# The last slices and the store of a fused FFT and two-layer MLP kernel, in another order

**Profile.** The page is one execution under the profiler, slowest core; times in us unless marked ns, Lnnn a source line. Parts: engine busy times, 40 slices in busy tenths (PEclk is TensorE's granted clock), DMA queues, the critical chain, the costliest instruction groups (busy, mean ns, idle before and its releaser), DMA issues.

```text
span 975.6 us, 12207 instructions
## 1 busy us (share of the span) xinstructions
PE 957.6 (98%) x4450; PEld 798.1 (82%) x4450; DVE 793.1 (81%) x891; ACT 625.1 (64%) x816; POOL 169.9 (17%) x184
## 2 busy tenths in 40 slices
PE   7989999999999999999999999999999999999997
PEld 7868888888888888887888888888888888888886
DVE  6489897887887997889798888878879878887765
ACT  3378887887887787777665555555555555555453
POOL 3478231322321551027000000000000000000000
PEclk9999999999999999999999999999999999999999
DMA  9511120210212346231310110011011011000101
GB/s 245 148 42 36 63 79 1 98 43 29 70 44 98 130 151 243 92 119 44 108 38 1 44 43 1 1 44 44 1 44 43 1 39 44 1 1 1 43 1 44
DMA packets 11704, 57.57 MB, mean 59 GB/s; under 512 B 1706, under 2 KB 2666, under 8 KB 8060
## 3 DMA queue, kind: packets, MB, share of 16 engines
q1 hardware_dynamic: 7628, 30.80, 9.4%
q0 software_dynamic: 4016, 25.99, 7.3%
HBM read 32.75 MB, written 24.01 MB: 58 GB/s over the span
## 4 chain that ended last, share of the span: by engine, by line
PE 58%; DVE 2%; issue 1%; ACT 0%; DVEq 0%; ACTq 0%
PE ACC L604 9%; PE ACC L605 9%; PE ACC L606 9%; PE PQ L556 8%; PE PQ L557 8%; PE PQ L558 8%; PE ACC L574 2%; PE ACC L575 2%; PE ACC L579 2%; DVE Gl L884 1%; DVE G L861 1%; PE PQ L537 0%; PE PQ L538 0%; PE PQ L539 0%; PE PQ L543 0%
## 5 line engine op out<-in xcount | busy, mean ns | idle before, releaser
L574 PE MATMUL ACC<-Gh,W 128*128 128x512 f32 x372 | 144.9, 389 | 2.4 <-DVE Gl L884 2.3
L884 DVE SCALAR_TENSOR_TENSOR Gl<-G,Gh 128x1024 fp32r<-128x1024 f32 (+1 forms) x96 | 122.5, 1276 | 27.1 <-ACT Gh L709 26.3
L575 PE MATMUL ACC<-Gl,W 128*128 128x512 f32 x372 | 143.7, 386 | 0.0
L886 DVE TENSOR_TENSOR Gl<-G,Gh 128x1024 fp32r<-128x1024 f32 (+1 forms) x96 | 115.2, 1200 | 17.7 <-ACT Gh L711 17.3
L604 PE MATMUL ACC<-Gh,W 128*128 128x512 f32 x324 | 124.8, 385 | 2.1 <-DVE Gl L886 2.1
L861 DVE SCALAR_TENSOR_TENSOR G<-H,G 128x1024 f32<-128x1024 f32 (+1 forms) x96 | 125.8, 1311 | 1.0 <-ACT G L730 1.0
L711 ACT ACTIVATE Gh<-G 128x1024 fp32r<-128x1024 f32 (+1 forms) x96 | 100.3, 1045 | 39.9 <-DVE G L876 34.7
L606 PE MATMUL ACC<-Gh,W 128*128 128x512 f32 x324 | 124.5, 384 | 0.0
L605 PE MATMUL ACC<-Gl,W 128*128 128x512 f32 x324 | 124.5, 384 | 0.0
L876 DVE SCALAR_TENSOR_TENSOR G<-H,G 128x1024 f32<-128x1024 f32 (+1 forms) x96 | 115.5, 1204 | 3.3
L579 PE MATMUL ACC<-Gh,W 128*128 128x512 f32 x372 | 113.4, 386 | 0.0
(11 more groups left out here) (112 smaller groups left out, 1801.8 us busy)
## 6 DMA issues: line engine op xcount, KB each, us to landing
w_scratch<-stage POOLq DMA_DIRECT2D x4, 1792.0 KB, 7.2
xr<-in_x SPq DMA_DIRECT2D x16, 384.0 KB, 12.5
raw<-in_w POOLq DMA_DIRECT2D x24, 256.0 KB, 4.4
W3a<-w_scratch POOLq DMA_DIRECT2D x3, 1792.0 KB, 11.0
y_scratch<-y_st SPq DMA_DIRECT2D x5, 1024.0 KB, 3.9
y_in<-y_scratch SPq DMA_DIRECT2D x5, 1024.0 KB, 4.8
out_y<-y_st SPq DMA_DIRECT2D x5, 1024.0 KB, 3.9
w_scratch<-stage POOLq DMA_DIRECT2D x4, 1024.0 KB, 4.9
```

The source lines that it names most:

```text
L574: mm(o, W2[:, f, 0, sl], Gh[:, j, c:c + w], start=f == 0, stop=False)
L575: mm(o, W2[:, f, 0, sl], Gl[:, j, c:c + w], start=False, stop=False)
L884: stt(Gl[:, j, 0:n], G[:, j, 0:n], bias, f32(Gh[:, j, 0:n]), ALU.add, ALU.subtract).then_inc(lo_ready, 1)
```

**Timings so far.**

- time, median of 3 runs: 978.06 us (978.02 to 979.47)
- the profiled execution's own time: 977.41 us
- its span in the profile: 975.6 us
- TensorE matmuls busy: 957.6 us (98%)
- VectorE busy: 793.1 us (81%)
- ScalarE busy: 625.1 us (64%)
- granted TensorE clock: 1.0

**Computes.**

```
X = fft over seq, then over dim, real part           # x: 2 x 3008 x 256
h1 = X @ w_in1;  g1 = elu(h1)                        # 6016 tokens, 256 -> 2048
y1 = g1 @ w_out1                                     # 2048 -> 256
h2 = y1 @ w_in2
g2 = maximum(h2, 0) + alpha * minimum(h2, 0)         # alpha: one value for each of 2048
out = g2 @ w_out2                                    # fp32
```

**Patch.** It acts on the last pair and what follows it. The last product of that pair (product 2) is issued ahead of the two quarters `down(b, 1)` and `down(b, 2)`. The slope of slice 191 is made by two ScalarE passes (Relu of -H, then a copy scaled by alpha) with one VectorE pass that joins them, where it was two VectorE passes. The remainders Gl of slices 190 and 191 are written in two pieces by sign, each with its own signal, and `down` of these slices takes the two plus quarters first, then the two minus quarters. The result of the last tile is stored by four transfers, plus before minus, each as soon as its own bank is copied; the minus transfers leave out the last 128 columns of the 512.

```diff
--- before.py
+++ after.py
@@ -164,6 +164,8 @@
         c11_ready, c12_ready, c21_ready, c22_ready = sem("c11_ready"), sem("c12_ready"), sem("c21_ready"), sem("c22_ready")
         acc_done, accp_ready, accm_ready = sem("acc_done"), sem("accp_ready"), sem("accm_ready")
         slope_ready = sem("slope_ready")
+
+        end_neg, end_slope, end_lo = sem("end_neg"), sem("end_slope"), sem("end_lo")
         block = ctx.enter_context(nc.Block())
 
         def f32(ap):
@@ -301,11 +303,14 @@
                 store_pieces(out, t - 2, t, TW)
             store_pieces(out, LAST - 1, NT, TW)
             d4 = out[LAST, :, :].rearrange("p (a b c) -> p a b c", a=2, b=ND)
+            m = TW - SKIP
             for d in range(ND):
                 sp.wait_ge(accp_ready, 2 * NT + d + 1)
+                sp.dma_start(d4[:, 0, d, :], y_st[:, 0, d, :]).then_inc(y_stored, 16)
+            for d in range(ND):
                 sp.wait_ge(accm_ready, 2 * NT + d + 1)
-                sp.dma_start(d4[:, :, d, :], y_st[:, :, d, :]).then_inc(y_stored, 16)
-            sp.wait_ge(y_stored, 16 * (2 * NT + 2))
+                sp.dma_start(d4[:, 1, d, 0:m], y_st[:, 1, d, 0:m]).then_inc(y_stored, 16)
+            sp.wait_ge(y_stored, 16 * (2 * NT + 4))
 
         @block.gpsimd
         def _(gp):
@@ -582,7 +587,9 @@
 
             def down(s, g):
                 j, d, sign = s % 2, g // 2, g % 2
-                if g == 0:
+                if s >= 2 * S1 - 2:
+                    pe.wait_ge(end_lo, 2 * (s - (2 * S1 - 2)) + sign + 1)
+                elif g == 0:
                     pe.wait_ge(lo_ready, s + 1)
                 if s < S1:
                     W, first, last, w = W2[:, s % NF, :, :], False, s == S1 - 1, (TW, WL - TW)[sign]
@@ -639,10 +646,14 @@
                 down(b, 0)
                 pe.wait_ge(u3_ready, n + 1)
                 product(n, 3, bank_b, TW, False)
-                down(b, 1)
-                down(b, 2)
+                if n < NT * NP - 1:
+                    down(b, 1)
+                    down(b, 2)
                 pe.wait_ge(c22_ready, n + 1)
                 product(n, 2, bank_e(n), m, False)
+                if n == NT * NP - 1:
+                    down(b, 1)
+                    down(b, 2)
                 down(b, 3)
 
             pe.wait_ge(w1_ready, 1)
@@ -659,8 +670,11 @@
                     down1(s - 3)
             for n in range(NT * NP):
                 pair(n)
-            for s in range(2 * S1 - 3, 2 * S1):
-                for g in range(4):
+            for g in range(4):
+                down(2 * S1 - 3, g)
+
+            for s in range(2 * S1 - 2, 2 * S1):
+                for g in (0, 2, 1, 3):
                     down(s, g)
 
         @block.scalar
@@ -752,7 +766,7 @@
                     copy_q(s + 1)
 
             def acc_plus(n, d):
-                act.wait_ge(acc_done, 3 * (n - NT + 1) + 2 * d + 1)
+                act.wait_ge(acc_done, 3 * (n - NT + 1) + (d if n == 2 * NT - 1 else 2 * d) + 1)
                 act.wait_ge(y_stored, y_free(n))
                 fn(y_st[:, 0, d, :], ACC[:, d, :], ACT.Copy).then_inc(accp_ready, 1)
 
@@ -804,6 +818,12 @@
                         ys_hi(t + 1, 3, ys_sum(t + 1, 3))
                     if p == 6:
                         ys_hi(t + 1, 2, y_block(2, 2))
+            w = TW + minus(NT * NP - 1)
+            act.wait_ge(c12_ready, NT * NP)
+            act.wait_ge(lo_ready, 2 * S1 - 2)
+            fn(G[:, 1, 0:w], H[:, 1, 0:w], ACT.Relu, scale=-1.0).then_inc(end_neg, 1)
+            act.wait_ge(end_neg, 1)
+            fn(G[:, 1, 0:w], G[:, 1, 0:w], ACT.Copy, scale=alpha_sb[:, NF - 2:NF - 1]).then_inc(end_slope, 1)
             g_hi(2 * S1 - 2, None)
             g_hi(2 * S1 - 1, None)
             for d in range(ND):
@@ -913,7 +933,7 @@
             def acc_minus(n, d):
                 m = TW if n % NT < LAST else TW - SKIP
                 if d == 0:
-                    dve.wait_ge(acc_done, 3 * (n - NT + 1) + 2)
+                    dve.wait_ge(acc_done, 3 * (n - NT + 1) + (3 if n == 2 * NT - 1 else 2))
                 else:
                     dve.wait_ge(down_done, NF * (n + 1))
                 dve.wait_ge(y_stored, y_free(n))
@@ -972,9 +992,15 @@
                 dve.wait_ge(p_done[2], n + 1)
                 tt(H[:, 1, TW:TW + m], bank_e(n)[:, 0:m], u2[:, 0:m], ALU.add).then_inc(c12_ready, 1)
                 join(S1 + 2 * n)
-            join(2 * S1 - 1)
-            g_lo(2 * S1 - 2, None)
-            g_lo(2 * S1 - 1, None)
+            w = TW + minus(NT * NP - 1)
+            dve.wait_ge(end_slope, 1)
+            stt(G[:, 1, 0:w], H[:, 1, 0:w], 0.0, G[:, 1, 0:w], ALU.max, ALU.subtract).then_inc(g_ready, 1)
+            for s in range(2 * S1 - 2, 2 * S1):
+                j = s % 2
+                dve.wait_ge(hi_ready, s + 1)
+                dve.wait_ge(down_done, s - 1)
+                for a, b in ((0, TW), (TW, w)):
+                    tt(Gl[:, j, a:b], G[:, j, a:b], f32(Gh[:, j, a:b]), ALU.subtract).then_inc(end_lo, 1)
             for d in range(ND):
                 acc_minus(2 * NT - 1, d)
```

**Forecast.** The prediction took two stretches to bound the kernel's end: the chain into TensorE's gap, and the store. Savings of 1.75 + 0.9 = 2.65 us turned 978.06 into 975.4 us, range 974.6 to 976.5.

**Outcome.** New time over old: 0.9967, so close to no change.

| | before | after |
|---|---|---|
| time, median of 12 runs each | 978.56 us (977.17 to 981.10) | 975.19 us (974.37 to 977.28) |
| ratio | | 0.9967, 95% interval 0.9958 to 0.9976 |
| the profiled execution's own time | 977.41 us | 975.23 us |
| its span | 975.6 us | 973.4 us |

The kernel is faster by 0.33%, about 3.2 us (2.3 to 4.1 by the interval). The forecast was 975.4, with a saving of 2.65.

A forecast was written before the change was run, and what follows sets the result against it.

The forecast's parts named there:

- The gap: TensorE's wait ahead of the last twenty-four matmuls, until VectorE has written Gl; matmuls start near 964.3, about 1.75 us saved.
- The store: Storing the last tile: ends about 2.5 us behind the matmuls rather than 3.5; counted as 0.9 us saved.
- bytes flow 1.2 after the first issue: In the final store, the first bytes were taken to move 1.2 us after the first transfer's issue.
- later issues: Issues of the final store after the first; they may take some saving back, so 0.9 us was counted.
- The rival: At the end, delayed Gh and serial latency of four stores eat the gain: 978.3 us; within 0.2% 0.20, slower 0.02.
- The first half: In the last pair, ScalarE's two extra passes delay Gh; no separate size given.
- The second half: Four final stores pay fixed latency one after the other: 3.2 us landing behind a fourth issue held back by 1.3.

**Why the prediction was right.**

The kernel got faster by 0.33% (0.24% to 0.42%), and two separate things did it: TensorE's gap ahead of the last 24 matmuls shrank from 2.13 to 0.37 us, which moved the last matmul 1.77 us forward, and the stretch from the last matmul to the end of the program shrank by 1.10 us. Together 2.87 us in the traces, counted in both kernels from the mark, a matmul of the last pair ahead of everything that the change moves; the forecast had 2.65. The measured medians differ by 3.4 us and the ratio says 3.2; its interval (2.3 to 4.1 us) holds 2.87, and what the traces leave unexplained is within the variation between executions. That the forecast of 975.4 us lies so close to the measured 975.19 is in part luck: it started from a median of 978.06, and the kernel before then had one of 978.56, so that a larger saving ended at almost the same time.

**The gap.** The forecast was that the gap is the end of one chain, from product 2 over H, G and Gl, and that it would shorten by 1.75 us. It was 1.76. Its parts, each shown by putting that part alone back:

- Product 2 ahead of two quarters of `down`: with it put back behind them the first matmul behind the gap and the last matmul came 1.10 us later. The forecast had 1.0, because it let VectorE start the addition that completes H only when its older remainder ended; the addition starts 0.08 ahead of that end (960.57 against 959.56 + 1.09 = 960.65).
- The slope of slice 191 on ScalarE: with it put back on VectorE the first matmul behind the gap came 0.25 us later. The change takes a VectorE pass of 0.68 away, but the two passes in its place take 0.96 and 1.05, and VectorE waits 0.38 for them. The forecast counted two passes of 0.95; the second, whose scale is read from alpha_sb, took 1.05. The Trainium skill, page ScalarE: Activation LUTs, section What ACT_TABLE_LOAD costs, says that an operand read through a [128,1] pointer adds about 93 ns to a pass; this trace agrees, with 1046 ns against 957 for the same 896 columns, though the two passes also differ in their function.
- The remainder in two pieces by sign: with one piece for each slice the first matmul behind the gap came 0.40 us later, the 1.09 of a whole one less the 0.69 of its first 512 columns, as forecast.

The three sum to 1.75, so hardly anything in them overlaps: each lies on the same chain. The small errors of the forecast (VectorE's start 0.09 too late, the end of ScalarE's slope 0.1 too early) cancelled, so that 1.75 came out so exactly is luck in its last tenth.

**The store.** The forecast had 0.9 us; it was 1.10 in the span. This is the term that was mis-sized. The failing number is "bytes flow 1.2 after the first issue", read from the old transfer and carried over to the new one. The old transfers needed 1.28 us from the start of their issue to the first byte, the new ones 0.84; with the old store of two transfers put back into the changed kernel it was 1.30 again. So the first byte came 0.98 us sooner against the end of the matmuls: 0.54 by the earlier issue and 0.44 by the shorter way to the first byte. The 0.13 MB left out bring the last byte another 0.28 forward, which is what was lost with all columns stored and nothing else changed. That makes 1.26 for the last byte, where the forecast had 1.0 (3.5 to 2.5 behind the matmuls; measured 3.53 to 2.25, so 1.28). The span kept only 1.10 of it. The forecast took off 0.1 for later issues; they left no gap in the bytes. What took some back was the stretch behind the last byte, by the packets in the traces 0.75 us before and 0.90 after. With all columns stored it was 0.76, so it goes with the shorter rows of the minus transfers; why is open.

**The rival.** The strongest way to the other side was that ScalarE's passes delay Gh and that four transfers pay their latency one after the other; the 978.3 us given for it isn't added up from its terms. The first half happened and cost nothing. Gh of slice 190 starts 4.09 us behind the mark, where it was 4.97 in the kernel before, but with the slope back on VectorE it starts at 3.87: the passes hold it back by 0.22. It still ends at 5.02, before VectorE, busy with the join of slice 191, starts to subtract at 5.22. The second half didn't happen. The four transfers overlap: bytes flow from 969.89 to 972.38 with no empty slice, since the next issue is made before the last transfer has ended.

What the forecast didn't see is that the order of the quarters and the four transfers belong together. In the kernel before, the four transfers alone moved the end of the span by only 0.65 us (the whole times, at a ratio of 1.0002, are too wide to show it), because the second plus bank is finished after a minus bank and the queues stood empty for 0.5 us in between. In the changed kernel, putting back the old two transfers cost 1.87 us, because both wait for minus banks that are now last: the new order with the old store is 0.77 us worse behind the last matmul than the kernel before (5.48 against 4.71). The changed kernel with only the order of the quarters put back wasn't run, so what the order by itself gives isn't shown; in the gap the three parts above leave 0.01 us for it.

**What to carry to other kernels.**

At the end of a program, follow one chain: the last wait of the busiest engine, back to the instruction that it hangs on, and move that instruction ahead of work that nobody waits for; here one product ahead of six matmuls that take 1.2 us brought 1.10. Time that an instruction has on the chain of waits is not what moving it is worth: ScalarE's two slope passes make up 2.0 us of the chain after the change and were worth 0.25, as the passes they replaced stood on it too. Order the last outputs so that what is finished first can be stored whole and at once, and change the order of the store together with the order of the work, because here the new store alone gave 0.65 us and the new order with the old store cost 0.77 behind the last matmul, where both together gave 1.10.

**What the runs showed of the hardware.**

- The form of a transfer sets when its first byte moves. A store of 128 x 512 from one row for each partition (256 KB) took 0.33 us to issue and had its first byte 0.82 to 0.85 us behind the start of the issue, in the six kernels that have it. A store of two such rows for each partition (512 KB) took 0.53 to 0.64 us to issue, and its first byte came 1.28 to 1.30 behind the start of the first one's issue (0.64 long), in two kernels. So 0.31 of the 0.45 us lie in the issue itself. Rows of 1.5 KB in place of 2 KB took as long to issue (0.33 us each for the last transfer of either kernel); whether rows or bytes make the rest of the difference wasn't tried. The Trainium skill, page DMA: Bandwidth & Descriptors, section Specifications, has about 0.6 us of first-byte latency for transfers issued by SyncE. Counted from the start of the issue the runs here show more (0.84 and 1.29), counted from its end about 0.5 and 0.65; the measurement decides.
- Transfers of 192 to 256 KB landed 2.1 to 2.3 us behind their issue (medians of two), with about 370 GB/s while the bytes flowed; two of 512 KB landed 3.2 and 3.5 us behind theirs (medians in the two kernels that have them).
- The last packet of the queue ended 0.74 to 0.76 us before the end of the span in the three kernels whose last rows have 2 KB, and 0.90 to 0.92 in the five whose last rows have 1.5 KB. The changed kernel and the one with all columns stored, which differ in nothing else, are one of each kind.
- The time up to the last pair varied by 0.8 us between the profiled executions of the eight kernels (marks at 958.29 to 959.13), though what differs between them lies behind it.
